# A new order of steps: second products of a level one stage later, small products beside expert work, evictions with places of their own

**Profile.** How to read it: one execution, slowest core, us unless ns; L and a number is a source line. 1 busy time by engine, 2 the same in 40 slices (tenths; PEclk the granted TensorE clock), 3 DMA queues, 4 the chain that set the end, 5 groups by cost and what they waited for, 6 DMA issues and landing times.

```text
span 1230.1 us, 49348 instructions
## 1 busy us (share of the span) xinstructions
PE 1161.3 (94%) x22128; PEld 1075.9 (87%) x22128; DVE 550.8 (45%) x962; ACT 563.1 (46%) x1348; POOL 460.6 (37%) x535
## 2 busy tenths in 40 slices
PE   4767999999999999999999999999999999999998
PEld 3667889989988989988989999999998898999887
DVE  5655534634634544543543463463453453442120
ACT  2653365355346345435436426535534534543415
POOL 6661154045036126215216305404603612611607
PEclk9988999999999999999999999999999999999999
DMA  6543132133122223222222213213213222311202
GB/s 200 160 115 95 46 99 83 44 99 96 45 83 69 69 80 86 71 78 72 86 67 78 84 34 109 85 45 97 84 50 89 67 73 75 92 28 31 81 17 65
DMA packets 99712, 96.08 MB, mean 78 GB/s; under 512 B 50992, under 2 KB 82480, under 8 KB 99248
## 3 DMA queue, kind: packets, MB, share of 16 engines
q1 hardware_dynamic: 99504, 92.94, 26.4%
HBM read 85.03 MB, written 3.93 MB: 72 GB/s over the span
## 4 chain that ended last, share of the span: by engine, by line
PE 87%; DVE 6%; ACT 3%; issue 2%; POOL 2%; DMA 0%; POOLq 0%; ACTq 0%; DVEq 0%
PE bank L584 33%; PE bank L461 20%; PE bank L625 12%; PE bank L607 8%; PE bank L478 3%; PE bank L485 3%; PE bank L501 2%; PE bank L530 2%; PE bank L491 2%; DVE t_b L793 2%; PE bank L558 1%; POOL wl L448 1%; DVE t_b L785 1%; POOL gl L442 1%; DVE ak L773 1%
## 5 line engine op out<-in xcount | busy, mean ns | idle before, releaser
L442 POOL TENSOR_TENSOR gl<-room,gh 128x256 fp32r<-128x256 f32 x192 | 148.8, 777 | 257.7 <-ACT room L722 257.0
L793 DVE TENSOR_TENSOR t_b<-bank,level 128x512 bf16<-128x512 f32 x120 | 82.5, 688 | 259.4 <-PE bank L461 259.4
L448 POOL TENSOR_TENSOR wl<-room,wh 128x320 fp32r<-128x320 f32 x192 | 169.5, 883 | 29.8 <-ACT wh L646 27.9
L646 ACT ACTIVATE x_b<-bank 128x512 bf16<-128x512 f32 x120 | 71.2, 593 | 151.8 <-PE bank L461 151.2
L430 POOL TENSOR_TENSOR nf<-nf,eye 128x512 f32<-128x512 f32 x24 | 30.8, 1284 | 272.4 <-ACT n_b L646 272.3
L625 PE MATMUL bank<-wh,gh 128*128 128x320 f32 x384 | 120.7, 314 | 9.8 <-POOL wl L448 9.5
L584 PE MATMUL bank<-x_hi,w_hi 128*128 128x256 f32 x648 | 119.7, 293 | 6.1 <-issue 5.1
L584 PE MATMUL bank<-x_hi,w_in_hi 128*128 128x256 f32 x576 | 117.7, 312 | 4.8 <-ACT room L722 3.9
L625 PE MATMUL bank<-wh,gl 128*128 128x320 f32 x384 | 118.3, 308 | 0.0
L625 PE MATMUL bank<-wl,gh 128*128 128x320 f32 x384 | 118.2, 308 | 0.0
L646 ACT ACTIVATE wh<-room 128x320 fp32r<-128x320 f32 x192 | 90.1, 470 | 58.2 <-PE bank L625 45.2
(11 more groups left out here) (113 smaller groups left out, 2455.6 us busy)
## 6 DMA issues: line engine op xcount, KB each, us to landing
room<-wo SPq DMA_DIRECT2D x192, 160.0 KB, 2.3
st<-bk SPq DMA_DIRECT2D x24, 512.0 KB, 4.0
dec<-wdec SPq DMA_DIRECT2D x24, 260.0 KB, 3.1
ak<-a_in SPq DMA_DIRECT2D x48, 128.0 KB, 4.0
r<-rv_in SPq DMA_DIRECT2D x24, 256.0 KB, 3.1
v<-rv_in SPq DMA_DIRECT2D x24, 256.0 KB, 2.9
tv<-vt_in SPq DMA_DIRECT2D x48, 80.0 KB, 2.7
vu<-vt_in SPq DMA_DIRECT2D x48, 80.0 KB, 2.7
```

What stands on the lines that cost most here:

```text
L442: pool.tensor_tensor(gl[:, n % M2 % GT, :], gr[:, n % GR, :], gh[:, n % M2 % GT, :], ALU.subtract).then_inc(gl_ok, 1)
L448: pool.tensor_tensor(wl[:, n % WS, :], wr[:, n % WR, :], wh[:, n % WS, :], ALU.subtract).then_inc(wl_ok, 1)
L646: return nc.scalar.activation(o, i, ACT.Copy, scale=scale)
L793: nc.vector.tensor_tensor(t_b[:, :, :], pt(P_T), wide(level_mask[x]), ALU.mult).then_inc(e_t, 1)
```

**Timings so far.**

| | before |
|---|---|
| time, median of 3 | 1229.24 us (1226.63 to 1232.98) |
| profiled execution, its time / its span | 1232.17 / 1230.1 us |
| TensorE busy, 0 to 110 us | 65.97 us |
| TensorE busy, 110 to 1160 us | 1032.80 us |
| TensorE busy, 1160 to 1230 us | 62.50 us |
| VectorE, ScalarE, GpSimd busy (whole span) | 550.8, 563.1, 460.6 us |
| eviction of t_b by VectorE / of x_b by ScalarE | 688 / 593 ns |
| granted TensorE clock, whole run | 0.992 |

**Computes.**

```python
def _attn_ref(r, k, v, w, a, b):          # 4 batches, 8 heads, 768 steps, head dim 40
    for t in range(S):
        y[:, :, t] = np.einsum('bhd,bhde->bhe', rt, state)
        Sa = np.einsum('bhde,bhe->bhd', state, at)
        state_decay = state * wt[:, :, None, :] - np.einsum('bhd,bhe->bhde', Sa, bt)
        state = state_decay + np.einsum('bhd,bhe->bhde', vt, kt)

x = attn_out.transpose(0, 2, 1, 3).reshape(3072, 320)
h = np.maximum(np.maximum(x @ w1, x @ w2), x @ w3)      # 320 -> 768
x = h @ w_out                                           # 768 -> 320
h = x @ w_in                                            # 320 -> 2048
sp = np.where(h > 20.0, h, np.log1p(np.exp(np.minimum(h, 20.0))))
out = (h * np.tanh(sp)) @ w_out2                        # 2048 -> 320
```

**Patch.** T_k, the product that makes the transposed inverse of level k, leaves stage g_k and follows the next stage (t, or r after the last level), with its eviction; t_b becomes two buffers for that. The product s moves from after g to a place behind a portion, y is split into y1 (64 rows) and y2 (128 rows, beside a portion), bt and kt move from the portion of stage r1 to stage r0, and VectorE's evictions of ru, y, ak and rv become steps re, ye, ae and ve. The order of s0 and rv, the scalings S0, S1, S3, S4 and the decay change places too. The portions keep theirs.

```diff
         nf = sb("nf", [PB, NPP, C])
         xf = sb("xf", [PB, NPP, C])
-        n_b, x_b, xt_b, t_b = (sb(n, [PB, NPP, C], BF16) for n in ("n_b", "x_b", "xt_b", "t_b"))
+        n_b, x_b, xt_b = (sb(n, [PB, NPP, C], BF16) for n in ("n_b", "x_b", "xt_b"))
+        t_b = [sb(f"t_b{q}", [PB, NPP, C], BF16) for q in range(2)]
         zt, ut, s0 = (sb(n, [PB, NPP, C]) for n in ("zt", "ut", "s0"))
...
-        SLOT = ("z P", "u", "P", "s", "sum ru", "P", "y", "decay S0 P O0", "s0", "S1 S2 P O1", "ak", "S3 P O2", "rv", "S4 P", "bt kt P", "")
-        CHAIN, NEXT = ("z", "u", "s", "sum", "ru", "y", "decay"), ("s0", "ak", "rv", "bt", "kt")
+        SLOT = ("z P", "u", "P s", "sum ru", "T0 y1 re", "P", "T1 rv", "y2 ye P O0", "T2 ak ve", "ae decay P O1",
+                "T3 s0", "S0 S2 P O2", "T4 bt kt", "S1 S3 P", "S4 P", "")
+        CHAIN, NEXT = ("z", "u", "s", "sum", "ru", "re", "y1", "y2", "ye", "decay"), ("s0", "ak", "ae", "rv", "ve", "bt", "kt")
+        TURN = ("T0", "T1", "T2", "T3", "T4")
         SCALE, SCATTER = ("S0", "S1", "S2", "S3", "S4"), ("O0", "O1", "O2")
...
                     if step in NEXT and step != "s0":
                         run(step, 0, 0)
+                    if step in TURN:
+                        run("gt", 0, TURN.index(step))
                     if step in SCALE:
...
                         if step in NEXT and g + 1 < NS and not (step == "s0" and last(g)):
                             run(step, g + 1, 0)
+                        if step in TURN and g + 1 < NS:
+                            run("gt", g + 1, TURN.index(step))
                         if step in SCATTER:
...
                     pe.wait_ge(e_t, NL * g + k + 1)
                     pe.wait_ge(e_xt, NL * g + k)
-                    tiles(P_X, xt_b, t_b, start="none").then_inc(p_x, 1)
-                    tiles(P_XT, t_b, xt_b, start="none").then_inc(p_xt, 1)
+                    tiles(P_X, xt_b, t_b[k % 2], start="none").then_inc(p_x, 1)
+                if kind == "gt":
+                    tiles(P_XT, t_b[k % 2], xt_b, start="none").then_inc(p_xt, 1)
                 if kind == "r":
...
                     pe.wait_ge(e_r, NN * g + k + 1)
                     pe.wait_ge(e_xt, NL * (g + 1))
-                    tiles(P_X, xt_b, t_b, start="none").then_inc(p_x, 1)
+                    tiles(P_X, xt_b, t_b[(NL + k) % 2], start="none").then_inc(p_x, 1)
                 if kind == "ak":
...
                     pe.wait_ge(v_landed, 16 * (g + 1))
                     pe.wait_ge(r_landed[g % 2], 16 * (g // 2 + 1))
-                    pe.wait_ge(e_s0, ends(g))
+                    pe.wait_ge(e_ru, g)
                     tiles(P_C, v, r[g % 2]).then_inc(p_rv, 1)
                 if kind == "bt":
                     pe.wait_ge(e_ak, g + 1)
                     turned(P_D, st[g % 2][:, 0, :, :]).then_inc(p_bt, 1)
                 if kind == "kt":
                     pe.wait_ge(e_rv, g + 1)
+                    pe.wait_ge(e_s0, ends(g))
                     turned(P_C, st[g % 2][:, 1, :, :]).then_inc(p_kt, 1)
                 if kind == "s0":
                     pe.wait_ge(t0_ok, g)
+                    pe.wait_ge(e_rv, g + 1)
                     for pp, h in STRAIGHT:
...
                     pe.wait_ge(e_u, 2 * g + 2)
                     crossed(P_C, ut, r[g % 2], C).then_inc(p_ru, 1)
-                if kind == "y":
+                if kind == "y1" and not first(g):
+                    pe.wait_ge(e_s, ends(g + 1))
+                    pe.wait_ge(e_s0, ends(g))
+                    tiles(P_D, s0, r[g % 2], start="first", passes_on=True)
+                if kind == "y2":
                     pe.wait_ge(e_s, ends(g + 1))
                     pe.wait_ge(e_rv, g + 1)
-                    if not first(g):
-                        pe.wait_ge(e_s0, ends(g))
-                        tiles(P_D, s0, r[g % 2], start="first", passes_on=True)
                     pe.wait_ge(e_ru, g + 1)
...
                 if kind == "ready":
                     pe.wait_ge(s_const, NC_FIRST)
-                if kind in ("n", "seed", "t", "g", "r", "c", "ak", "rv", "bt", "kt", "s0"):
+                if kind in ("n", "seed", "t", "g", "gt", "r", "c", "ak", "rv", "bt", "kt", "s0"):
                     prepare(kind, g, x)
-                elif kind in ("z", "u", "s", "ru", "y"):
+                elif kind in ("z", "u", "s", "ru", "y1", "y2"):
                     chain(kind, g)
...
                     act.wait_ge(p_x, NX * g + 2 + x)
                     copy((x_b if x < NL - 1 else xf)[:, :, :], pt(P_X)).then_inc(e_x, 1)
+                if kind == "gt":
                     act.wait_ge(p_xt, NL * g + x + 1)
...
                 if kind == "n":
                     dve.wait_ge(p_n, g + 1)
-                    nc.vector.tensor_tensor(t_b[:, :, :], pt(P_T), wide(pair), ALU.mult).then_inc(pair_ok, 1)
+                    nc.vector.tensor_tensor(t_b[1][:, :, :], pt(P_T), wide(pair), ALU.mult).then_inc(pair_ok, 1)
                     dve.wait_ge(pair_ok, g + 1)
-                    nc.vector.tensor_tensor(xt_b[:, :, :], t_b[:, :, :], wide(eye_b), ALU.add).then_inc(x0_ok, 1)
+                    nc.vector.tensor_tensor(xt_b[:, :, :], t_b[1][:, :, :], wide(eye_b), ALU.add).then_inc(x0_ok, 1)
                     nc.vector.tensor_tensor(nf[:, :, :], pt(P_T), wide(lower), ALU.mult).then_inc(e_n, 1)
                 if kind == "t":
                     if g == 0:
                         dve.wait_ge(s_const, NC_FIRST + 6 * (x + 1))
                     dve.wait_ge(p_t, NL * g + x + 1)
-                    nc.vector.tensor_tensor(t_b[:, :, :], pt(P_T), wide(level_mask[x]), ALU.mult).then_inc(e_t, 1)
+                    nc.vector.tensor_tensor(t_b[x % 2][:, :, :], pt(P_T), wide(level_mask[x]), ALU.mult).then_inc(e_t, 1)
                 if kind == "r":
                     dve.wait_ge(p_r, NN * g + x + 1)
-                    nc.vector.scalar_tensor_tensor(t_b[:, :, :], pt(P_T), -1.0, wide(eye), ALU.mult, ALU.add).then_inc(e_r, 1)
-                if kind == "ak":
+                    nc.vector.scalar_tensor_tensor(t_b[(NL + x) % 2][:, :, :], pt(P_T), -1.0, wide(eye), ALU.mult, ALU.add).then_inc(e_r, 1)
+                if kind == "ae":
                     dve.wait_ge(p_ak, g + 1)
...
                             final = nc.vector.tensor_copy(kb[HALF[h], h, par::2, 0:D], pt(P_C)[rows, h::2, 0:D])
                     final.then_inc(e_kt, 1)
-                if kind == "rv":
+                if kind == "ve":
                     dve.wait_ge(p_rv, g + 1)
+                    if g == 0:
+                        dve.wait_ge(s_const, NC_ALL)
                     for h, rows in enumerate(HALF):
...
                         final = nc.vector.memset(tv[rr, h, :, 0:D], 0.0)
                     final.then_inc(t0_ok, 1)
-                if kind == "ru":
+                if kind == "re":
                     dve.wait_ge(p_ru, g + 1)
                     for h in range(2):
                         rows = HALF[1 - h]
                         final = nc.vector.tensor_tensor(rvu[rows, h, :, :], pt(P_C)[rows], half_wide(upper, rows), ALU.mult)
                     final.then_inc(e_ru, 1)
-                if kind == "y":
+                if kind == "ye":
                     dve.wait_ge(p_y, g + 1)
```

**Estimate beforehand.** From 110 to 1160 us TensorE itself was taken as the bound (busy 1032.80 of 1050 us), so only waits and seams could shrink: 3 + 4 + 3 - 2 = 8 us, so 1221 us, 1211 to 1232 us eight times in ten.

**Effect.** The kernel now needs 1.5% more time.

| | before | after |
|---|---|---|
| time, median of 4 runs | 1230.03 us (1226.63 to 1232.98) | 1248.76 us (1247.25 to 1250.06) |
| ratio after / before, 95% interval | | 1.0151 (1.0128 to 1.0175) |
| span of the profiled execution | 1230.1 us | 1248.2 us |
| granted TensorE clock, whole run | 0.992 | 0.980 |

The change made the kernel 18.7 us slower (18.1 us between the two profiled executions), where about 8 us faster was forecast. The first question is where in the run the time went. The state product z (a marker that comes once per chunk) shows it: in TensorE's timeline these are the third, fourth and last z of the kernel before.

A forecast was written before the change was run, and what follows sets the result against it.

The forecast's parts named there:

- 2 us for the start: Start, without portions to hide in: a loss of 2 us charged against the gains.
- two steps: Start: VectorE waits for the last constants two stages earlier, and the next chunk's scaling comes later; 2 us charged.
- The wait for t_b: TensorE's 4.4 us of waits for VectorE's t_b, filled by T_k; 3 us gained, as g also waits for xt_b.
- The seams: Groups of 128-row products among 64-row ones, ten per chunk before, nine after, about 0.18 us each; 4 us gained.
- The wait for low weights: 7.9 us in ten pieces, at the portion where ScalarE also evicted bt; evictions leave the portions' heads, 3 us gained.
- The way to the other side that was named: ve, ae and decay pile up on VectorE, 0.5 us late in 24 chunks; start loses 6 us; near 1238 us.

The follow-up runs named there:

- the run with long fillers: The changed kernel plus filler products (128x128 of the identity, results unread) in TensorE's waits while there are no portions: 1246.54 us, ratio to before 1.0148.

**Why the prediction was wrong.**

**The main cause: three chunks of the start that have no portions beside them.** The prediction charged 2 us for the start; it cost 17.5 of the 18.1 us between the two profiled executions. The state product z that ends the third chunk of the start came at 115.79 us instead of 98.34, the next one, the first behind expert work, at 167.89 instead of 150.37, and from there to the last z both orders take the same time (976.07 us before, 977.03 after). With the old order put back for the start alone the kernel took 1229.74 us, beside 1229.29 for the kernel before (ratio 1.0009, 0.9992 to 1.0026). The new table spreads steps so that a portion of expert work of 3 to 5 us lies between a product and its use. Where there is no portion, the moved steps and their evictions stand on the path. The prediction saw that the start has "no portions to hide in" but sized it by two steps, instead of by the waits of the start's own rows. Of these two, VectorE's wait for the last constants does not appear in the trace, and the late scaling made the next chunk's first product wait 3.2 us in three chunks (1.57, 0.66 and 0.93 us).

**What happened in the start: more waits, and then a lower clock.** Up to the second z (the end of the second chunk) TensorE does the same 1201 matmuls in 37.89 us of busy time before and 46.51 us after, and it idles 28.69 and 34.20 us. The 5.5 us of added idle time come from waits such as 1.51 us of s0 for the decay, 1.88 us of the refinement for xf (evicted by ScalarE behind s0's copy and a copy of a weight) and 0.66 us of n for the scaled ak. The 8.6 us of added busy time are the same products at the lower clock: from 70 to 85 us it was granted at 0.50, 1.2 of 2.4 GHz, and 32 products took 1.97 us instead of 1.15. It fell during the second of two waits, of 1.51 and 1.88 us, that had only two short groups between them. The Trainium skill, page "TensorE: Matmul & The Clock Gate", Part 1, says that the lower clock is the default and that activity lifts it; the rows of this start agree: the first products run at the slower pace (sixteen in 0.45 us, where they take 0.27 us later), and so do those behind the two waits. The prediction had no term for the clock at all. Short filler products in these waits brought the kernel from 1248.76 to 1243.62 us and the second z 6.9 us forward, of 14.1 us lost by then; in the old order of the start they brought nothing (1231.43 against 1229.74 us). So both parts are real, about half each up to the second z. How they share the third chunk stays open, since a stall of another kind, in which TensorE waits for nothing that the profile shows, fell in it differently in each run (none in two of them, up to 4.8 us in the others).

**Which of the moved steps.** None that was put back alone gave the loss back. With the next chunk's products, their evictions, the decay and the scalings all at their former places in the start, the kernel took 1238.15 us, which gives back 10.6 of 18.7 us. Taken back singly, its parts did harm: the scalings and the decay alone gave 1256.59 us, since VectorE then had them ahead of the level's t_b (a wait of 3.13 us in the start, and 3.6 us more in the chunks with portions), and bt and kt alone, in the start, gave 1255.40 us, since kt's eviction then stood ahead of the scaling that n waits for (8.5 us in three waits, against 3.2). Taking back the moved T_k alone gave 1248.05 us, no change that can be told from scatter. Such single moves also change the queues of the other engines, so they do not price a step by itself, and the loss is not divided further than this.

**The wait for t_b, 3 us of gain forecast: nothing.** The mechanism was right and the price wrong. The wait fell from 4.4 to 1.8 us, but T_k's eviction, now just ahead of g, brought a new wait of 3.0 us for xt_b: 4.8 us in place of 4.4. The prediction named this wait and charged 1.4 us for it. What it did not see is that the rest of the new order lengthens the wait for t_b: with T_k alone put back it was 6.9 us, so T_k's place took 5.1 us from it, of which 2.5 us made good what the other moves had added.

**The seams, 4 us of gain forecast: nothing.** The prediction counted groups of 128-row products among 64-row ones, ten before and nine after in each chunk, at 0.18 us. TensorE's busy time over the twenty chunks with portions did not shrink (959.07 us before, 959.67 after). The count was of the wrong thing. Three matmuls of a portion ahead of s still take 0.45 us from start to start, as ahead of 64-row products, although s uses 128 rows: going from 128*128 to 128*40 costs the same 0.10 us. And bt and kt, which stood directly ahead of a portion, now stand alone, so that a seam is paid ahead of them and another ahead of the portion (0.35 and 0.37 us for sixteen products that take 0.27 without a seam). The Trainium skill, page "TensorEngine Tiling (Array Packing)", Key Properties, says that a change of tiling mode drains the engine; the rows agree, and price it at 0.08 to 0.10 us here.

**The wait for low weights, 3 us of gain forecast: nothing.** The forecast was that GpSimd's low weights would come sooner once ScalarE's eviction of bt had left the portion that waits for them. The wait was 7.9 us and is 7.8, in ten waits of 0.8 us at the same place, although that eviction has left. So that eviction was not what set it; what does was not tried.

**The way to the other side that was named** (VectorE piling up, 1238 us) had the direction and one of the waits, s0's for the decay. It put 0.5 us in each of 24 chunks and 6 us in the start. The chunks with portions lost nothing (977.03 against 976.07 us), and the start lost 17.5 us, three times as much.

**What to carry to other kernels.**

A schedule that hides latencies behind filler work has to be judged apart where the filler is absent: the first and last rounds of a software pipeline may deserve a table of their own, and here the old order in the start undid the whole loss. Where TensorE already waits between small products, price an added wait twice, once as idle time and once as the clock that it may cost; here, up to the second chunk's end, 5.5 us of idle time came with 8.6 us of slower products. A place in an in-order table is shared by every engine, so moving one step back alone does not price that step: it lands in a queue that the other steps have changed.

**What the runs showed that was not expected.**

- The clock's record and the pace of the rows disagree at the very start. Both traces show a granted clock of 1.00 from 0 to 30 us, while sixteen bf16 products take 0.45 us from start to start there and 0.27 us later. After the change the slow pace lasts to about 37 us (32 products in 1.98 us at 32.84 us), still at a recorded 1.00; the pace of the rows is the safer sign.
- TensorE stalls for nothing that the profile shows ("issue"), also in the middle of a group of one operation: 3.69 us between the first four and the last twelve of sixteen products at 80 us before, 2.44 us in the run with long fillers, 4.6 us between the first 18 and the last 14 of 32 products in that with bt and kt back. Ahead of the first portion every run shows one of 4.3 to 5.1 us. The long ones fall in the start, where the weights are loaded; what they are was not tried.
- Joining products of the same number of rows to a portion does not save the seam between the two if their columns differ: 0.45 against 0.35 us for the last three matmuls of the portion.
